# First ticks of a chunked recurrence and order of the mixers' steps: small products and preparations moved, input turned first

## The diff under test

1. The schedule of small products and of preparations in ticks 0 to 5: three a tick in ticks 2 (preparations) and 4 (small products) become two, and the rest is done one or two ticks later.
2. Of the small products of a tick only the first stays between "L" and "RV"; the others go behind the corrections "U".
3. Mixers: the turns of the input x come first in their step; ScalarE's four copies of constants move from step 0 to step 2; the scores of unit 12 of a batch come behind the MLP's turns; the last products of the mixed tiles wait for `hn` only after the attended ones are issued.

```diff
 def small_units(k):
-    late = {0: (11, 14), 1: (14, 16), 2: (16, 19), 3: (19, 22), 4: (22, 25)}
+    late = {0: (11, 14), 1: (14, 16), 2: (16, 19), 3: (19, 22), 4: (22, 24), 5: (24, 26)}
...
 def prep_units(k):
-    late = {-3: (11, 16), 0: (16, 19), 1: (19, 22), 2: (22, 25), 3: (25, 28)}
+    late = {-3: (11, 16), 0: (16, 19), 1: (19, 22), 2: (22, 24), 3: (24, 26), 4: (26, 28), 5: (28, 30)}
...
# TensorE, recurrence (and so in the list of fills and on ScalarE)
                 if live(a):
                     scores(a, "L")
-                for f in small_units(k):
+                for f in small_units(k)[:1]:
                     small(f)
                 if live(a):
                     scores(a, "RV")
...
                 if live(s):
                     corrections(s)
+                for f in small_units(k)[1:]:
+                    small(f)
                 if live(m_):
                     moves(m_)
...
+    def scores_late(n):
+        return n == PAIRU
...
# TensorE, mixers (and so in the list of fills, on ScalarE and VectorE)
             def mixed(a, h, i):
                 o = begin(("u", a, h, i))
-                freed(("h", a, 1))
                 freed(("ot", a, NBLK - 1))
                 cs, ts = slice(i * P, (i + 1) * P), slice(h * HALF, (h + 1) * HALF)
                 pairs = [p for k in range(2) for p in hi_lo(lambda n: wo[:, n, k, cs], lambda n: ots[:, 2 * n + k, ts])]
-                pairs += [(hn[:, k, cs], wt2[:, k, ts]) for k in range(2)]
-                product(o[:, 0:HALF], pairs).then_inc(full, 1)
+                product(o[:, 0:HALF], pairs, last=False)
+                freed(("h", a, 1))
+                product(o[:, 0:HALF], [(hn[:, k, cs], wt2[:, k, ts]) for k in range(2)], first=False).then_inc(full, 1)
...
-                    if a < B and 0 <= n + 1 < NU:
+                    if a < B:
+                        for h, i in x_fills(j):
+                            turn_x(a, h, i)
+                    if a < B and 0 <= n + 1 < NU and not scores_late(n + 1):
                         scores(a, n + 1)
...
                     if a < B:
+                        if 0 <= n + 1 < NU and scores_late(n + 1):
+                            scores(a, n + 1)
                         if late_turn(n) is not None:
                             turn_attended(a, late_turn(n))
-                        for h, i in x_fills(j):
-                            turn_x(a, h, i)
...
# ScalarE, mixers
-                    if p == 0 and j == 0:
+                    if p == 0 and j == 2:
                         act.wait_ge(consts_in, 3 * 16)
                         cp(kl[HD:P, :, :], ident[HD:P, 0:1]..., ACT.Copy, scale=0.0).then_inc(cast, 1)
```

More of the change, by code:

```diff
@@ L56, in small_units @@
     n = k + LEAD
-    return range(n, n + 1) if 0 <= n < UB or 25 <= n < NUNIT else range(0)
+    return range(n, n + 1) if 0 <= n < UB or 26 <= n < NUNIT else range(0)
 def prep_units(k):
-    late = {-3: (11, 16), 0: (16, 19), 1: (19, 22), 2: (22, 25), 3: (25, 28)}
+    late = {-3: (11, 16), 0: (16, 19), 1: (19, 22), 2: (22, 24), 3: (24, 26), 4: (26, 28), 5: (28, 30)}
     if k in late:
@@ L65, in prep_units @@
     n = k + LEAD + 4
-    return range(n, n + 1) if 0 <= n < UB or 28 <= n < NUNIT else range(0)
+    return range(n, n + 1) if 0 <= n < UB or 30 <= n < NUNIT else range(0)
 def load_x(sp, x_dram, b, xin, x_in):
@@ L96, in recurrence @@
         a, m, s, y = k, k - 1, k - 2, k - 3
-        fills += [(x, n) for x, n in [("UT", y), ("LV", m), ("L", a)] + [("N", f) for f in small_units(k)] +
-                  [("RV", a), ("RU", y), ("TA", m), ("TR", a), ("ST", s), ("WT", m), ("U", s), ("Y", y)] if live(n)]
+        fills += [(x, n) for x, n in [("UT", y), ("LV", m), ("L", a)] + [("N", f) for f in small_units(k)[:1]] +
+                  [("RV", a), ("RU", y), ("TA", m), ("TR", a), ("ST", s), ("WT", m), ("U", s)] +
+                  [("N", f) for f in small_units(k)[1:]] + [("Y", y)] if live(n)]
     BY_ACT = ("TR", "UT", "LV", "N", "TA", "ST", "WT")
@@ L640, in mask_small, with stage_small @@
                 last.then_inc(amn_ready, 1)
+            def stage_small(f):
+                u, g = unit(f)
+                nh = HEADS[g]
+                if f >= PN:
+                    act.wait_ge(n_out[f % PN], f // PN * 16)
+                cp(nstage[:, f % PN, 0:nh, :], got(("N", f))[:, 0:nh * C].rearrange("p (j t) -> p j t", t=C), ACT.Copy)\
+                    .then_inc(free_a, 1)
             zero(carry[:, :, :].rearrange("p x e -> p (x e)"))
@@ L655, in _ @@
                         mask_small(f)
[L656 to L662, removed]
+                for f in small_units(k)[:1]:
+                    stage_small(f)
                 if live(m_):
@@ L914, in mixers @@
             n = j - ATT
-            if a < B and 0 <= n + 1 < NU:
+            if a < B:
+                fills += [("x", a, h, i) for h, i in x_fills(j)]
+            if a < B and 0 <= n + 1 < NU and not scores_late(n + 1):
                 fills.append(("s", a, n + 1))
@@ L925, in mixers @@
             if a < B:
-                fills += [("x", a, h, i) for h, i in x_fills(j)]
+                if 0 <= n + 1 < NU and scores_late(n + 1):
+                    fills.append(("s", a, n + 1))
                 if late_turn(n) is not None:
@@ L1410, in _ @@
                     if a < B:
+                        if 0 <= n + 1 < NU and scores_late(n + 1):
+                            exps(a, n + 1)
                         if late_turn(n) is not None:
@@ L1560, in _ @@
                     if a < B:
+                        if 0 <= n + 1 < NU and scores_late(n + 1):
+                            maxes(a, n + 1)
                         if late_turn(n) is not None:
```

## The program it belongs to

```python
for t in range(S):                                   # B, H, S, D = 4, 8, 768, 40
    y[:, :, t] = einsum('bhd,bhde->bhe', r_t, state)
    Sa = einsum('bhde,bhe->bhd', state, a_t)
    state = state * w_t[:, :, None, :] - einsum('bhd,bhe->bhde', Sa, b_t)
    state = state + einsum('bhd,bhe->bhde', v_t, k_t)
x = y.transpose(0, 2, 1, 3).reshape(4, 768, 320)
logits = x @ w_gate                                   # 4 experts, the best 2 get softmax weights
for e in range(4):
    q, k, v = x @ wq[e], x @ wk[e], x @ wv[e]         # 320 -> 64
    a = softmax(causal(q @ k.T / 8))
    out += chosen_weight(e) * (a @ v @ wo[e])         # 64 -> 320
h = relu(out.T @ w_tok1) @ w_tok2                     # 768 -> 256 -> 768
u = out + h.T
result = u + relu(u @ w_ch1) @ w_ch2                  # 320 -> 1536 -> 320
```

## Where the time went without the edit

| | |
|---|---|
| median of 3 runs | 1218.65 us (1217.64 to 1219.72) |
| profiled execution | 1218.34 us, span 1216.6 us |
| TensorE matmul busy | 1104.6 us (91%), mean granted clock 0.983 |
| VectorE busy | 651.9 us (54%) |
| ScalarE busy | 468.4 us (39%) |
| GpSimd busy | 339.7 us (28%) |

### One profiled run, no edit

How to read it: one execution, slowest core, us unless ns; L and a number is a source line. 1 busy time by engine, 2 the same in 40 slices (tenths; PEclk the granted TensorE clock), 3 DMA queues, 4 the chain that set the end, 5 groups by cost and what they waited for, 6 DMA issues and landing times.

```text
span 1216.6 us, 29730 instructions
## 1 busy us (share of the span) xinstructions
PE 1104.6 (91%) x11950; PEld 975.5 (80%) x11950; DVE 651.9 (54%) x1756; ACT 468.4 (39%) x1380; POOL 339.7 (28%) x576
## 2 busy tenths in 40 slices
PE   2279999999999999996778999999999999999998
PEld 0168888888888888885656888988889889898898
DVE  8966767777676555544662454523545334554111
ACT  6143444444444322334552433423344333443211
POOL 6148749559495481100630000000000000000000
PEclk9988999999999999997899999999999999999999
DMA  8464373463643413232221000010000000000000
GB/s 196 134 142 111 89 178 88 118 174 96 161 117 82 121 46 88 58 94 83 70 75 40 1 12 1 12 51 1 1 12 12 24 28 1 12 12 1 11 12 22
DMA packets 101116, 78.65 MB, mean 65 GB/s; under 512 B 68108, under 2 KB 92676, under 8 KB 100980
## 3 DMA queue, kind: packets, MB, share of 16 engines
q1 hardware_dynamic: 100980, 76.76, 23.7%
HBM read 62.58 MB, written 14.16 MB: 63 GB/s over the span
## 4 chain that ended last, share of the span: by engine, by line
PE 43%; DVE 5%; ACT 4%; issue 1%; DMA 0%; SPq 0%; ACTq 0%; DVEq 0%
PE bank L1053 23%; PE ybank L1053 10%; PE bank L1214 3%; PE bank L1199 2%; DVE mx L1514 2%; PE sbank L1188 1%; ACT probs L1370 1%; PE sbank L1189 1%; PE ybank L1290 1%; DVE h L1533 1%; ACT h L1377 1%; DVE on L1527 1%; ACT qks L1353 1%; PE bank L1227 1%; DVE probs L1575 0%
## 5 line engine op out<-in xcount | busy, mean ns | idle before, releaser
L1053 PE MATMUL bank<-us,wc 128*128 128x256 f32 x1152 | 151.5, 284 | 0.0
L1533 DVE SCALAR_TENSOR_TENSOR h<-bank,h 128x512 fp32r<-128x512 f32 x72 | 49.8, 692 | 179.2 <-ACT h L1377 179.2
L1053 PE MATMUL ybank<-wc,h 128*128 128x320 f32 x864 | 144.4, 314 | 0.0
L1053 PEld LDWEIGHTS bank<-us,wc 128*128 128x128 f32 x1152 | 142.7, 189 | 1.6 <-issue 0.5
L1113 POOL CAST qks<-qks 64x384 fp32r<-64x384 f32 x24 | 12.1, 503 | 444.0 <-ACT qks L1353 443.5
L1053 PEld LDWEIGHTS ybank<-wc,h 128*128 128x128 f32 x864 | 129.0, 189 | 0.2
L1370 ACT ACTIVATE probs<-sbank,nm 128x128 f32<-128x128 f32 (+5 forms) x84 | 53.3, 635 | 128.0 <-DVE nm L1515 128.0
L747 DVE SCALAR_TENSOR_TENSOR stt<-cbank,total,bd 120x120 f32<-120x120 f32 (+1 forms) x198 | 66.5, 336 | 52.8 <-PE cbank L516 47.4
L387 POOL TENSOR_TENSOR invs<-invs,outer 128x31 f32<-128x31 f32 (+15 forms) x155 | 84.8, 547 | 12.1
L382 POOL TENSOR_TENSOR outer<-mats,invs 128x31 f32<-128x31 f32 (+15 forms) x155 | 79.9, 515 | 19.1 <-DMA invs<-in_eye 9.7
L1377 ACT ACTIVATE h<-bank 128x512 fp32r<-128x512 f32 x72 | 43.0, 597 | 107.4 <-PE bank L1053 105.7
(11 more groups left out here) (155 smaller groups left out, 2650.2 us busy)
## 6 DMA issues: line engine op xcount, KB each, us to landing
pack<-in_em SPq DMA_DIRECT2D x17, 720.0 KB, 6.6
rmask<-in_rz SPq DMA_DIRECT2D x60, 180.0 KB, 2.8
pack<-in_em SPq DMA_DIRECT2D x60, 120.0 KB, 2.4
decay<-in_wz SPq DMA_DIRECT2D x17, 255.0 KB, 4.1
vtok<-in_vn SPq DMA_DIRECT2D x6, 640.0 KB, 5.5
probs<-x_scratch SPq DMA_DIRECT2D x4, 960.0 KB, 5.4
out<-yst SPq DMA_DIRECT2D x24, 160.0 KB, 1.9
x_scratch<-ystage SPq DMA_DIRECT2D x60, 60.0 KB, 1.6
```

What stands on the lines that cost most here:

```text
L1053: m = nc.tensor.matmul(o, l, rr, start=first and n == 0, stop=last and n == len(pairs) - 1)
L1533: v.scalar_tensor_tensor(h2[:, i % 3, 1, :, :], o, 0.0, f(h2[:, i % 3, 0, :, :]), ALU.max, ALU.subtract)\
```

## On the chip

Faster: a run takes 1.2% less time than it did.

The changed kernel takes 1201.35 us (median of 4 runs, 1199.3 to 1203.69) against 1219.18 us of the kernel before beside it: a ratio of 0.9875, 95% interval 0.985 to 0.99 (the two medians alone divide to 0.985, the lower end of it, so by time the gain is 15 to 18 us). The profiled execution has a span of 1199.8 us, 16.8 us less than before. TensorE's matmuls are busy for 1101.4 us (92%), 3.2 us less than before, so nearly all of the gain is idle time that has gone.

A forecast was written before the change was run, and what follows sets the result against it. TensorE, busy for 91% of the span, was taken to bound the kernel, leaving only gaps and low-clock stretches to win. 9 + 3.5 + 6 + 2 + 0.5 = 21 us, less 3 for new waits: 1218.65 - 18 = 1201 us, range 1195 to 1211.

The forecast's parts named there:

- the first ticks: Recurrence's first ticks: fewer extra preparations and moved small products free TensorE from waiting for VectorE's mask; 9 us gained.
- the batches: Later batches: waits for the turned input (6 us) and hn (2 us) go, moved scores give 0.5 us.
- a deduction for new waits: Whole kernel: 3 us of the summed 21 us given back for new waits.
- both slow ticks: First ticks: second vanishes (5 us); first loses its wait (2 us) and, half the time, its low clock (4, counted 2).
- strongest way to a slower kernel: First gaps only move, low clock kept; input turned first delays channel products 2 us per batch: 1222 us; slower 0.03.
- a lost tick at the lower clock: First ticks: behind each wait the granted clock falls to 0.53 and 0.50; a 7.3 us tick takes 13.
- The inversion's wait: Behind VectorE's inversion: the 20.1 us stay, as the values product waits there and the tinv load ends the idle time.
- Start of the mixers: After the last tick: with x turned first the projection starts about 3 us earlier and the scores keep 3.5 us.
- the turned input: Later batches: the projection's waits, 6.5 us over three batches, go as the other block's turns lie between; 6 us counted.
- `hn`: Later batches: its waits of 2.6 us go behind the attended products; 2 us counted.
- the moved scores: Later batches: they hide a 1.4 us wait but start their own exponentials later; 0.5 us.

## Looking back

### Why the prediction came out right, and which of its steps did not

The forecast was 1201 us; the measured time is 1201.35 us, 0.9875 (0.985 to 0.99) of the time before. The total was met by luck, as two errors cancelled: the first ticks gave 1.3 us in the profile, and nothing clear of noise in a run of their own, where 9 us were expected, and the batches gave about 13 us where 5.5 were left after a deduction for new waits.

**The main cause** of the gain is that the input's turns now come first at each batch boundary. It carries some 7 to 9 us of it. With that reorder alone, put into the kernel before, the time fell by 7.1 us (ratio 0.9929, 0.9907 to 0.9952); with it alone taken out of the changed kernel the kernel took 1208.98 us, a ratio of 0.9939 (0.9915 to 0.9963), which is 0.0064 or about 7.8 us above the ratio of the whole change. TensorE before (boundary into batch 2):

```profile
829.77 1.14 PE L1146 MATMUL bank<-ident,probs 128*128 128x128 f32 x9
833.07 1.64 PE L1053 MATMUL bank<-xts,wqkv 128*128 128x384 f32 x8 [2.15 <-DVE xts L1470]
834.54 1.15 PE L1146 MATMUL bank<-ident,probs 128*128 128x128 f32 x9
836.44 1.67 PE L1053 MATMUL bank<-xts,wqkv 128*128 128x384 f32 x8 [0.75 <-DVE qks L1479]
```

and after:

```profile
819.43 1.15 PE L1161 MATMUL bank<-ident,probs 128*128 128x128 f32 x9
820.77 2.17 PE L1068 MATMUL bank<-us,wc 128*128 128x256 f32 x16 [0.19 <-DVE us L1564]
822.78 1.14 PE L1161 MATMUL bank<-ident,probs 128*128 128x128 f32 x9
824.35 3.07 PE L1068 MATMUL bank<-xts,wqkv 128*128 128x384 f32 x16 [0.43 <-DVE h L1554]
```

Before, the projection followed the turns at once and waited 2.15 us for their drain, and the next one 0.75 us more. After, the other block's product (`us,wc`) and the second turns fill that time, and of 2.90 us idle 0.62 us are left.

**First ticks: the step that failed.** The forecast was that taking one extra preparation from VectorE in two ticks, and moving two of three small products, would end both slow ticks for 9 us. Those two did end: tick 5 begins at 93.28 us instead of 102.67, 9.4 us earlier. But tick 5 itself now takes 13.4 us instead of 7.3, and with the new recurrence alone the whole kernel took 1217.09 us against 1217.12, a ratio of 1.000 (0.9983 to 1.0016). The forecast had named this as part of its strongest way to a slower kernel: the first gaps only move and keep the low clock. That part came true; the loss at the batches that was to go with it did not. The forecast's sum followed only VectorE and TensorE. The preparation of unit 24, moved one tick later, has another customer, GpSimd, which scales the unit's keys before ScalarE can mask them; in its new place it stands, beside that of unit 25, which was always there, behind GpSimd's inversion, which waits for its matrices (changed kernel, timeline of GpSimd, then of ScalarE):

```profile
79.53 0.83 POOL L349 TENSOR_TENSOR amask<-pack,hm 120x384 f32<-120x384 f32 x1
91.61 0.26 POOL L383 TENSOR_TENSOR outer<-mats,invs 128x31 f32<-128x31 f32 x1 [11.25 <-DMA invs<-in_eye]
...
94.88 0.71 POOL L360 TENSOR_TENSOR pack<-pack,suffix 120x256 f32<-120x256 f32 x1
95.55 0.45 POOL L362 TENSOR_TENSOR pack<-pack,scale 120x128 f32<-120x128 f32 x1
```

```profile
96.03 2.04 ACT L642 ACTIVATE amaskn<-pack,hm 120x128 f32<-120x128 f32 x6 [4.92 <-POOL pack L362]
```

VectorE had finished unit 24 at 83.1 us and unit 25 at 86.9 us, so the scaling of unit 24, which began at 94.88 us, had its input 11.8 us earlier. In the kernel before the same inversion waited too, for 6.21 us, but unit 24 was scaled ahead of it, and the tick that needs unit 25 opened only at 102.67 us:

```profile
79.87 0.68 POOL L359 TENSOR_TENSOR pack<-pack,suffix 120x256 f32<-120x256 f32 x1 [0.36 <-DVE scale L736]
...
87.95 0.25 POOL L382 TENSOR_TENSOR outer<-mats,invs 128x31 f32<-128x31 f32 x1 [6.21 <-DMA invs<-in_eye]
```

After the change the load of the matrices is itself later: it was issued at 85.57 us instead of 82.96, as the last small product that it needs is among those moved behind the corrections. With the two scalings put ahead of the inversion in GpSimd's order, and nothing else changed, the wait of 2.44 us and the low clock were gone, the tick took 8.1 us, the last tick began 5.0 us earlier and the kernel took 1197.44 us (ratio 0.9839, 0.9798 to 0.988, which still overlaps the changed kernel's).

**The clock.** The forecast priced a lost tick at the lower clock right: the two slow ticks before took 13.3 to 13.5 us, with a granted clock down to 0.53 and 0.50 in windows of 5 us, and the new slow one takes as long, with 0.66 in the two windows from 95 to 105 us, while the same tick took 7.3 us before. In windows of 1 us the changed kernel's clock is 1.00 up to 96 us, falls within the wait of 2.44 us, is 0.50 in each window from 97 to 103 us and 1.00 again from 104 us (columns: us, busy of PE, PEld, DVE, ACT, POOL, PEclk, DMA):

```profile
97.00:98.00 1.00, 0.55 (x8) 0.23 (x8) 0.00 (x0) 0.93 (x5) 1.00 (x3) 0.50 1.06 293
...
104.00:105.00 1.00, 1.00 (x36) 0.81 (x32) 1.00 (x4) 1.00 (x5) 1.00 (x2) 1.00 0.00 0
```

The Trainium skill, "TensorE: Matmul & The Clock Gate", Part 1, says that the gate has only two levels, 1.2 and 2.4 GHz. The trace agrees with two levels: 0.50 and 1.00 are the values of all these windows but the two in which the clock changes. The wait of 2.44 us thus cost 5 to 6 us: the tick took 13.4 us with it, 8.1 us without it and 7.3 us in the kernel before.

**The inversion's wait** stayed, as forecast: 21.2 us in place of 20.1, with the values product behind it, and the load of the inverses still ended the idle time (63.52 us against 63.55).

**Start of the mixers: the size nearly right, the cause in part.** The forecast had the projection start 3 us earlier because the input is turned first. The first projection starts at 560.31 us instead of 564.45; 1.3 us of that were brought along from the recurrence, which leaves 2.8 us. Those come from the constants, whose copies no longer hold ScalarE ahead of the input: with the constants moved and the input turned last the projection starts just as early after the last tick (9.9 us, against 10.0), and with the input turned first and the constants left in place it does not (12.8 us, as in the kernel before). The constants alone were not run. The input's order gives 1.0 to 1.1 us of its own between there and the first maximum. That maximum comes only 2.5 us sooner after the last tick, not 3.5: the copies of the constants moved behind the first projection's copy and now hold up the second one's.

```profile
563.26 0.99 ACT L1371 ACTIVATE qks<-bank 64x384 fp32r<-64x384 f32 x2 [2.07 <-PE bank L1068]
564.37 1.49 ACT L1413 ACTIVATE qks<-ident 64x1536 fp32r<-64x1536 f32 x1
...
566.99 0.48 ACT L1371 ACTIVATE qks<-bank 64x384 fp32r<-64x384 f32 x1
```

**Batches: the mechanism right, the terms too small.** For the turned input 6 us were forecast, from a wait row of 6.5 us; three boundaries gave 2.2 us or more each. For `hn`, an operand of the last products of the mixed tiles, 2 us were forecast from a row of 2.6 us; putting its wait back in front of all of them lengthened each of four batches by 0.9 us, 3.6 us in all by the stages (by time alone, 1202.94 us, it is within the noise). For the moved scores 0.5 us were forecast; it is 0.65 us in each of three batches: the 4.2 us of waits for the probabilities went, 4.0 us came back as waits for ScalarE's queue, and still the stretch is shorter. And the 3 us deducted for new waits were not lost on top of this: besides ScalarE's queue no wait row after 600 us grew by more than 0.6 us.

**What stays open.** Turning the input first gives 2.2 us a boundary when added to the kernel before, and 3.3 us at the later two is lost when it is taken out of the changed one; with the input last the later wait for `hn` seems to gain nothing at the boundary. Why the two overlap so was not tried. Why the clock falls at other places too, and at other ones in each execution (in the last ticks of the changed kernel's profile six products took 1.64 us instead of 0.93), was not settled either; it may be a good part of the spread of some 8 us between runs of one kernel.

### What to carry to other kernels

When a producer's work is moved to a later slot, follow its product through every engine's program order, not only to the engine that had the wait: here GpSimd sat idle for 11 us, for the last 8 of them with the needed input ready, because a waiting inversion stood ahead of it. At a seam between two independent blocks, issue the step with the long drain first and let the other block's products fill the drain; waits that stood alone in a nearly full TensorE came back in full here. A forecast that matches the total should still be compared stage by stage: here some 8 us missing in the first ticks were hidden by as much more than forecast in the batches.

### What the runs showed of the hardware that was not expected

A wait of TensorE can cost more than its row says without any fall of the clock: the 0.64 us wait for `hn` lengthened the stretch by 0.9 us, at a granted clock of 1.00. Part of it is seen in the rows: back to back, one group of products starts 0.16 us before the record of the one ahead of it ends, and that overlap is lost where TensorE waits. And profiled executions of the same code differ by where the clock falls: in kernels with the same recurrence the last tick began at 549.9 to 554.0 us, while the stages between batches agreed mostly within 0.1 us; in such a kernel an effect of 1 to 3 us is read from the stages, not from the time.
